# The expert products of the last two experts, each split into rounded and rest parts

**Profiler page.** One profiled execution on the slowest core, in us unless ns is written; L12 is line 12 of the kernel. 1 busy time (PEld: TensorE's weight loads), 2 busy tenths in 40 slices (PEclk: granted clock), 3 DMA queues, 4 the chain that ended last, 5 costly groups with the idle time before them and its releaser, 6 DMA issues.

```text
span 491.4 us, 8510 instructions
## 1 busy us (share of the span) xinstructions
PE 473.3 (96%) x3022; PEld 414.4 (84%) x3022; DVE 341.8 (70%) x1108; ACT 170.8 (35%) x354; POOL 137.3 (28%) x213
## 2 busy tenths in 40 slices
PE   7999999999999999999999999999999999999992
PEld 5878878788889899779989988998997899899871
DVE  5777777879888998999789779968966600400451
ACT  3577778723143111433223033322302331220340
POOL 5577877520220300151131112113112141010111
PEclk9899999999999999999999999999999999999996
DMA  8987783110360540092441045045105437000001
GB/s 258 297 257 249 254 260 111 34 33 0 147 229 0 205 171 1 2 336 82 167 167 64 5 176 215 23 169 169 59 5 199 192 119 279 0 23 0 1 21 43
DMA packets 30040, 61.75 MB, mean 126 GB/s; under 512 B 6576, under 2 KB 19760, under 8 KB 25904
## 3 DMA queue, kind: packets, MB, share of 16 engines
q0 software_dynamic: 6592, 39.85, 22.0%
q1 hardware_dynamic: 22544, 20.53, 13.3%
q10 hardware_dynamic: 864, 0.84, 0.6%
HBM read 54.93 MB, written 6.29 MB: 125 GB/s over the span
## 4 chain that ended last, share of the span: by engine, by line
PE 88%; DVE 5%; DMA 2%; issue 1%; ACT 1%; SPq 0%; POOL 0%; DVEq 0%; POOLq 0%
PE psum L1157 17%; PE psum L1174 14%; PE psum L1264 6%; PE psum L1239 5%; PE psum L1246 5%; PE psum L1240 4%; PE psum L1208 4%; PE psum L945 4%; PE psum L1209 4%; PE psum L954 4%; PE psum L1218 4%; PE psum L980 4%; PE psum L977 2%; PE psum L1106 2%; PE psum L1186 2%
## 5 line engine op out<-in xcount | busy, mean ns | idle before, releaser
L1174 PE MATMUL psum<-xs,w_sb 128*128 128x192 f32 x512 | 87.0, 328 | 0.0
L1157 PE MATMUL psum<-shared,w_sb 128*128 128x192 f32 x512 | 84.6, 326 | 0.1
L1157 PEld LDWEIGHTS psum<-shared,w_sb 128*128 128x128 f32 x512 | 83.4, 190 | 1.3 <-issue 0.8
L1174 PEld LDWEIGHTS psum<-xs,w_sb 128*128 128x128 f32 x512 | 83.0, 190 | 0.0
L1546 DVE TENSOR_SCALAR_CACHE_REDUCE key_wide<-keys,thr 128x1536 bf16<-128x1536 f32 x35 | 63.3, 1808 | 0.6
L694 POOL DMA_INDIRECT w_sb<-w,widx x32 | 31.5, 984 | 95.8 <-DVE widx L1639 65.5
L718 POOL TENSOR_TENSOR gain<-spread,cst 128x1 f32<-128x1 f32 x12 | 6.8, 564 | 163.3 <-DVE spread L1701 162.4
L1668 DVE TENSOR_TENSOR yT_lo<-psum,yT_hi 128x384 fp32r<-128x384 f32 x16 | 8.8, 554 | 52.0 <-ACT yT_hi L824 51.8
L1239 PE MATMUL psum<-wout_hi,turned_hi 128*128 128x512 f32 x96 | 38.6, 402 | 1.1 <-ACT turned_hi L824 1.1
L777 ACT ACTIVATE keys<-keys,nmax 128x184 f32<-128x184 f32 x96 | 37.3, 439 | 5.3 <-DVE nmax L1378 5.3
L1208 PE MATMUL psum<-win_hi,yT_hi 128*128 128x512 f32 x96 | 38.5, 401 | 0.0
(11 more groups left out here) (186 smaller groups left out, 848.5 us busy)
## 6 DMA issues: line engine op xcount, KB each, us to landing
shared<-vT SPq DMA_DIRECT2D x8, 384.0 KB, 6.3
shared<-v_main SPq DMA_DIRECT2D x8, 384.0 KB, 3.8
x_rows<-xs SPq DMA_DIRECT2D x8, 384.0 KB, 5.0
shared<-kT SPq DMA_DIRECT2D x7, 384.0 KB, 6.6
shared<-qT SPq DMA_DIRECT2D x7, 384.0 KB, 5.6
w_sb<-w_in SPq DMA_DIRECT2D x4, 512.0 KB, 5.1
w_sb<-w_out SPq DMA_DIRECT2D x8, 256.0 KB, 5.0
w_sb<-v_tail SPq DMA_DIRECT2D x16, 48.0 KB, 3.9
```

What stands on the lines that cost most here:

```text
L1157: mm = pe.matmul(turn[u % 2][:, i * CAP:(i + 1) * CAP], w1_sb[:, par, first:first + P], xT[:, c, :], start=(c == 0), stop=(c == KC - 1))
L1174: mm = pe.matmul(turn[u % 2][:, (d % 2) * CAP:(d % 2 + 1) * CAP], w2_sb[:, par, first:first + P], hT[:, c, :], start=(c == 0), stop=(c == ...
```

**Timings so far.**

| what | value |
|---|---|
| median of 3 runs | 491.75 us (491.6 to 494.04) |
| the profiled execution | 493.21 us, span 491.4 us |
| granted clock of TensorE, mean | 0.989 |
| PE busy | 473.3 us (96%) |
| DVE busy | 341.8 us (70%) |
| ACT busy | 170.8 us (35%) |
| chain that ended last | PE 88%, DVE 5%, DMA 2% |

**Computes.**

```python
def _moe_ref(x, w_gate, w1, w2) -> np.ndarray:
    N, D = x.shape                       # 1536, 512
    E = w_gate.shape[1]                  # 8
    cap = N // E                         # 192
    ...
    for e in range(E):
        mask = assigned == e
        h = np.maximum(x[mask] @ w1[e], 0.0)   # w1[e]: 512 x 1024
        out[mask] = h @ w2[e]                  # w2[e]: 1024 x 512
```

**Patch.** For experts 6 and 7 (`SPLIT`), both products use float32r parts. ACT rounds the weights into the other weight buffer, and DVE writes the rest in the place of the raw weights, in four pieces per matrix. Tokens and hidden values are kept as pairs, rounded and rest side by side (2 x 192 columns). Each product is then one matmul of the rounded weights with 384 columns and one of the rest weights with the 192 rounded columns; the two column sets of a result are added by DVE (`tensor_reduce`) into `pair_sum`, ACT makes the rounded part of that and DVE the rest. A hidden or y unit is one 128-row block, not two, so that these experts have 8 and 4 units where they had 4 and 2. The pair buffers lie over memory that is no longer used (`w1_split` is `w1_sb` seen as float32r, `x_pair` is `keys`, `h_first` is `xs`, `h_second` is `key_wide`). As the rounded weights of expert 6 lie in the buffers of expert 7, the gathers of expert 7 wait for expert 6's `hidden` and `product`. The gather of w2 for expert 6 goes ahead of its tokens, and slots, flags and row numbers of expert 7 are made within expert 6.

```diff
+SPLIT = (E - 2, E - 1)
+PIECES = 4
...
+def hidden_units(r):
+    return FC if r in SPLIT else FC // 2
+def y_units(r):
+    return KC if r in SPLIT else KC // 2
+def y_before(r):
+    return sum(y_units(i) for i in range(r))
...
+        def rounded(name, shape):
+            return nc.alloc_sbuf_tensor_at(name, shape, F32R, offset=(nc.sbuf_base + 31) // 32 * 32)
+        h_second = rounded("h_second", [P, FC // 2, 2, CAP])
         key_wide = sb("key_wide", [P, NT * P])
+        x_pair = rounded("x_pair", [P, KC, 2, CAP])
         keys = sb("keys", [P, N])
         neg = keys[:, 0:4 * COLS].rearrange("p (s h c) -> p s h c", s=2, h=2)
         nmax = sb("nmax", [P, 2, 2])
         prob = keys[:, 4 * COLS:4 * COLS + 2 * SCOLS].rearrange("p (s c) -> p s c", s=2)
         rden = sb("rden", [P, 2, 2])
+        h_first = rounded("h_first", [P, FC // 2, 2, CAP])
         xs = sb("xs", [P, LOOP_UN, P])
+        def h_pair(c):
+            return (h_first if c < FC // 2 else h_second)[:, c % (FC // 2), :, :]
         wg_sb = sb("wg_sb", [P, 2 * KC, E])
...
+        w1_split = rounded("w1_split", [P, 2, KC * FF])
         w1_sb = sb("w1_sb", [P, 2, KC * FF])
+        w2_split = rounded("w2_split", [P, 2, FC * DM])
         w2_sb = sb("w2_sb", [P, 2, FC * DM])
+        pair_sum = sb("pair_sum", [P, 2, CAP])
...
             def gather_w1(r):
-                gather_weights(r, w1, w1_sb, in_w1)
+                gather_weights(r, w1, w1_sb, in_w1, hidden_filled[r - 1] if r - 1 in SPLIT else y_filled[r - 2])
             def gather_w2(r):
-                gather_weights(r, w2, w2_sb, in_w2)
+                gather_weights(r, w2, w2_sb, in_w2, y_filled[r - 1] if r - 1 in SPLIT else y_filled[r - 2])
...
+                if r + 1 == SPLIT[0]:
+                    gather_w1(r + 1)
+                    gather_w2(r + 1)
...
+            def empty_split_tokens(r):
+                for i, (first, n) in enumerate(zip(slots_of(r), (HI, LO))):
+                    u = at["tokens", r] + i
+                    empty(u, x_pair[:, :, 0, first:first + n], turn[u % 2][:, 0:KC * n].rearrange("p (c n) -> p c n", c=KC))
+            def empty_split_hidden(r, f):
+                k = sum_unit[at["hidden", r] + f]
+                act.wait_ge(sum_ready, k)
+                act.activation(h_pair(f)[:, 0, :], pair_sum[:, k % 2, :], ACT.Relu).then_inc(unit_emptied, 1)
+            def empty_split_y(r, d):
+                first, k = (r % 2) * CAP, sum_unit[at["y", r, d]]
+                act.wait_ge(sum_ready, k)
+                act.activation(yT_hi[:, d, first:first + CAP], pair_sum[:, k % 2, :], ACT.Copy).then_inc(unit_emptied, 1)
+            def round_w1(r, pieces):
+                act.wait_ge(in_w1[r % 2], 32 * (r // 2 + 1))
+                act.wait_ge(unit_filled, hidden_filled[r - 1])
+                for j in pieces:
+                    act.activation(w1_split[:, 1 - r % 2, piece(j)], w1_sb[:, r % 2, piece(j)],
+                                   ACT.Copy).then_inc(w1_hi_ready, 1)
+            def round_w2(r, pieces):
+                act.wait_ge(in_w2[r % 2], 32 * (r // 2 + 1))
+                act.wait_ge(unit_filled, y_filled[r - 1])
+                for j in pieces:
+                    act.activation(w2_split[:, 1 - r % 2, piece(j)], w2_sb[:, r % 2, piece(j)],
+                                   ACT.Copy).then_inc(w2_hi_ready, 1)
...
+                for f in range(hidden_units(r)):
+                    if r in SPLIT:
+                        empty_split_hidden(r, f)
+                    else:
+                        empty_hidden(r, f)
                     if r == 0:
                         add_flags(1, 3 + f)
+                    if r == SPLIT[0] and f == 1:
+                        round_w2(r, range(3, 4))
+                    if r == SPLIT[1] and f in (1, 3):
+                        round_w2(r, range((f + 3) // 2, (f + 5) // 2))
                 if r == 0:
                     add_flags(1, STEPS - 1)
-                for d in range(KC // 2):
-                    empty_y(r, d)
+                for d in range(y_units(r)):
+                    if r in SPLIT:
+                        empty_split_y(r, d)
+                    else:
+                        empty_y(r, d)
                     if r != 1 and turns_keys(r, 2 * d + 1):
                         empty_keys(r + 2)
                 if r == 1:
                     empty_keys(3, range(2))
                     hidden_exp(0)
                     empty_keys(3, range(2, KEY_UNITS))
+                if r == SPLIT[0]:
+                    round_w1(r + 1, range(PIECES))
                 if r == 0:
                     empty_tokens(1)
                 for n in tiles_after(r):
+                    ahead = r + 1 == SPLIT[0] and n == tiles_after(r)[0]
                     if n >= 1:
                         empty_turned(n - 1)
                         if n == 1:
                             hidden_squares(0)
+                        if ahead:
+                            round_w1(r + 1, range(2))
                         hidden_exp(n)
+                        if ahead:
+                            round_w1(r + 1, range(2, PIECES))
+                        elif r + 1 == SPLIT[0]:
+                            round_w2(r + 1, range(2, 3))
                     if r and n == tiles_after(r)[-1] and r + 1 < E:
-                        empty_tokens(r + 1)
+                        if r + 1 in SPLIT:
+                            empty_split_tokens(r + 1)
+                        else:
+                            empty_tokens(r + 1)
+                        if r + 1 == SPLIT[1]:
+                            round_w2(r + 1, range(2))
                     if n >= 1:
                         empty_out(n - 1)
                     if 1 <= n < ROWS - 1:
                         hidden_squares(n)
+                    if ahead:
+                        round_w2(r + 1, range(2))
...
             def unit_free(u):
-                if u >= 2:
+                if u - 2 in sum_unit:
+                    pe.wait_ge(sum_ready, sum_unit[u - 2])
+                elif u >= 2:
                     pe.wait_ge(unit_emptied, u - 1)
                 if u - 2 in y_unit:
                     pe.wait_ge(y_lo_ready, y_unit[u - 2])
+                if u - 2 in x_unit:
+                    pe.wait_ge(x_lo_ready, x_unit[u - 2])
                 if u - 2 in norm_unit:
                     pe.wait_ge(turned_lo_ready, norm_unit[u - 2])
@@ -1176,111 +1286,56 @@
                 if d % 2:
                     mm.then_inc(unit_filled, 1)
...
+            def split_products(u, high, low, pair, first, last):
+                both = turn[u % 2][:, 0:2 * CAP]
+                if not last:
+                    pe.matmul(both, high, pair.rearrange("p s n -> p (s n)"), start=first, stop=False)
+                mm = pe.matmul(turn[u % 2][:, 0:CAP], low, pair[:, 0, :], start=False, stop=False)
+                if last:
+                    mm = pe.matmul(both, high, pair.rearrange("p s n -> p (s n)"), start=False, stop=True)
+                return mm
+            def hidden_split(r, f):
+                par, k = r % 2, SPLIT.index(r)
+                u = at["hidden", r] + f
+                if f == 0:
+                    pe.wait_ge(x_lo_ready, 2 * k + 2)
                 unit_free(u)
+                for c in range(KC):
+                    if f == 0:
+                        pe.wait_ge(w1_lo_ready, PIECES * k + c + 1)
+                    cols = slice(c * FF + f * P, c * FF + (f + 1) * P)
+                    mm = split_products(u, w1_split[:, 1 - par, cols], w1_split[:, par, cols], x_pair[:, c, :, :],
+                                        c == 0, c == KC - 1)
                 mm.then_inc(unit_filled, 1)
+            def product_split(r, d):
+                par, k = r % 2, SPLIT.index(r)
+                u = at["y", r, d]
+                unit_free(u)
                 for c in range(FC):
+                    if d == 0:
+                        pe.wait_ge(h_lo_ready, FC * k + c + 1)
+                        if c % 2 == 0:
+                            pe.wait_ge(w2_lo_ready, PIECES * k + c // 2 + 1)
+                    cols = slice(c * DM + d * P, c * DM + (d + 1) * P)
+                    mm = split_products(u, w2_split[:, 1 - par, cols], w2_split[:, par, cols], h_pair(c), c == 0, c == FC - 1)
+                mm.then_inc(unit_filled, 1)
+            def split_expert(r):
+                for f in range(FC):
+                    hidden_split(r, f)
+                for d in range(KC):
+                    product_split(r, d)
+                    if r == SPLIT[0] and d == 1:
+                        row_numbers(r + 1)
...
-                    if r + 1 == E - 2:
-                        row_numbers(E - 1)
                     dense_in(begun[1])
                     dense_out(begun[1] - 1, following=r + 1)
...
+            def split_x(r):
+                for i, (first, n) in enumerate(zip(slots_of(r), (HI, LO))):
```

(157 more changed lines are left out.)

21 lines of the change are left out of this document (9 added, 12 removed).

**After the run.** Run time stayed within half a per cent, down by 0.41%.

The kernel with the change takes 490.71 us (median of 14 runs, 489.23 to 491.8), the kernel before 491.73 us (14 runs beside them, 491.48 to 494.3). The ratio is 0.9959, with a 95% interval of 0.9942 to 0.9975: 2.0 us faster, with 1.2 to 2.9 us inside the interval. The forecast was 487.9 us. The ratio is that of the means (490.51 and 492.54 us); the medians alone differ by 1.0 us. Each kernel's times spread over some 2.5 us, with gaps: before, eight lie from 491.48 to 491.75 us and six from 493.42 to 494.3 us; with the change, six lie from 489.23 to 489.89 us and eight from 490.59 to 491.8 us. The two medians stand at different places in these groups, so the ratio is the better measure here.

What follows compares the result with a forecast made beforehand. TensorE was taken to bound the last two experts' stretch: 6.4 us gained by cheaper matmuls less 2.5 us of waits on DVE, about 4 us gained, gives 487.9 us, range 484.5 to 491.8.

Steps and rivals of the forecast that it cites:

- TensorE sets the end there: From `hidden` of expert 6 through both last experts' dense tiles, the chain of waits stays on TensorE; DVE stands idle 37.7 us.
- A pair of matmuls, one of 384 columns and one of 192, costs about 0.275 us: In both experts' products, each 0.325 us float32 matmul becomes a 0.275 us pair: 3.2 us less an expert, 6.4 us for both.
- Waits on DVE give back 2.5 us: In both experts, weight pieces, the tokens' rest before `hidden` and the sum before `dense_in` hold TensorE, 2.5 us in sum.
- The pieces between hidden units: Two or three 1024-column weight pieces, 1.2 us each on DVE, fall between hidden units, each holding TensorE about 0.5 us.
- The late gathers of expert 7 are in time: Expert 7's w1 gather starts near 406 us and is done, with rounding and rests, near 420 us, before needed near 427 us.
- The way to the other side: Expert 7's w1 lands late, DVE's sums outlast TensorE's hidden units; 5 us more of waits, 494 us; slower given 0.10.

**Why the forecast was right in direction and half right in size.**

The main cause of the measured outcome: split operands shorten each of the four expert products from 10.40 us to 9.12 us where TensorE does not wait, 5.1 us in all, and waits on DVE's added work (at the head of `dense_in` on DVE and then ACT) give back 3.4 us of it. So 1.7 us stay in the changed stretches of the traces, against 2.0 us by the ratio of all runs (0.9959, interval 0.9942 to 0.9975).

- *TensorE sets the end there.* Right. Everything that shortened its waits in these stretches shortened the time.
- *A pair of matmuls, one of 384 columns and one of 192, costs about 0.275 us, so 6.4 us are gained.* This term was too high by a quarter of what it yields. The forecast had the right two parts, 0.17 us for 384 columns and a floor of 0.11 us for 192, whose sum is 0.28 us, and then took a value below it without a reason. The pair measured 0.285 us. With 128 columns in place of 192 it stayed 0.285 us; as three matmuls of 192 columns the work took 0.335 us; with 384 columns in both it took 0.35 us. That is 5.1 us and not 6.4 us.
- *Waits on DVE give back 2.5 us.* The second mis-sized term: 3.4 us came back. The items that the forecast named (0.5 us for each of two or three pieces of weights, 0.3 to 0.5 us each for the rest of the tokens and the sum ahead of `dense_in`, for two experts) add up to between 2.2 and 3.5 us, and 2.5 us was taken. Measured, the three pieces between hidden units cost 0.58, 0.65 and 0.80 us, 2.0 us together; the two heads of `dense_in` 0.45 to 0.49 us each, as forecast; the rest of the tokens nothing. Not foreseen were 0.35 us in the second and third hidden unit of expert 7, behind the two pieces that DVE had still to make when `hidden` began, and 0.1 us where the row numbers interrupt a product.
- *The pieces between hidden units are the largest part.* Right, and shown: with these three rests left out, TensorE's work unchanged, `hidden` of expert 6 fell from 9.70 to 9.13 us and that of expert 7 from 10.91 to 9.47 us, and 1.97 us came off. The sum's length counts too: with a copy of 0.36 us in place of the sum of 0.56 us, 1.57 us came off with all pieces in place. ACT's rounding, on which DVE waits in its order, plays a small part in the change (DVE idle for 0.26 us ahead of the last piece) and a large one as soon as a piece is asked for earlier: cut into halves, the first behind the second unit, `hidden` of expert 7 stayed at 10.99 us with DVE idle for 1.11 us behind ACT. With one rounding moved ahead and the halves spread evenly it fell to 9.56 us.
- *The late gathers of expert 7 are in time.* Right: w1's rests ended near 419.6 us and `hidden` began at 426.3 us, and no wait of TensorE names a gather. The margin of w2 was small: it landed 0.7 us before ACT came to round it. The rest of the tokens became a wait of 1.4 us only in a version that put pieces of w2 ahead of it on DVE.
- *The way to the other side*, DVE's sums outlasting TensorE's hidden units with 5 us more of waits: the mechanism is there, with 0.9 us more than the forecast's 2.5 us. The change turned into a loss when the three pieces were made by GpSimd: the kernel took 498.51 us.

So the direction and the mechanism were forecast; of the 3.9 us forecast, 1.3 us were lost by the price of the pair and 0.9 us by the waits.

A lesson on comparing single profiles: the two profiled spans differ by 3.8 us, and 2.0 us of them arose before any changed code, 1.55 us of these in one stretch of 3.41 us at half clock. Read alone they would have confirmed the forecast of 3.9 us.

What stays open: what lowers TensorE's granted clock for such a stretch in some executions and not in others. The traces show that it happens and what it costs, not why. Open too is what the floor of 0.11 us is made of.

The best version found keeps the change and adds three things. ACT rounds three of the four pieces of expert 7's w2 ahead of its hidden units. DVE makes the remaining rests in halves of 512 columns, one every second unit. `dense_in` waits for each block of y where it needs it. With the gate of one tile also put behind `hidden` of expert 7, and the token rows of expert 7 one unit earlier, it took 487.05 us, ratio 0.9895 (0.9874 to 0.9916) to the kernel before; these last two are worth little (the three things alone add up to 2.70 of the 2.84 us).

**What to carry to other kernels.**

Price a split product by its matmuls, not its columns: a narrow matmul of a pair cost 0.11 us here with 128 or 192 columns, so put the two uses of the same weights side by side in one wide matmul, and expect no gain from narrowing the other. When a second engine must keep up with units of about 1 us through two buffers, the length of the longest single operation between two units counts, and so does an in-order wait on a third engine; cut such work into pieces that fit a unit's slack, and have their inputs ready before. Wait for each block at the matmul that reads it, not for the last block at the first. Before comparing two profiles, look for stretches at half clock in each: one of 3.4 us was as large as the effect looked for.

**What the runs showed of the hardware.**

- A float32r matmul on a 128x128 block took 0.11 us start to start with 128 or 192 columns, 0.175 us with 384 and 0.227 us with 512, at a granted clock of 1.00 (2.4 GHz). With 192 columns the next matmul on the same block came after the same 0.11 us. Bf16 matmuls of 2 columns on a 128x128 block came 0.025 us apart.
- A 1024-column float32 subtraction took 2.38 us on GpSimd and 1.22 us on DVE, and a DVE operation with two operands in SBUF stood still beside it (2.77 us in place of 0.35 us).
- TensorE's granted clock fell to 0.50 (1.2 GHz) for 3.41 us in the trace of the kernel before, and TensorE fell 1.55 us behind in it. With the three pieces on GpSimd it fell twice in the studied stretch, for 3.41 and 6.82 us, around the end of waits of TensorE of 1.7 and 4.0 us; pairs then took twice as long, 0.53 us in place of 0.285 us.
- Between DVE and GpSimd it also works the other way: GpSimd's issue of the w2 gather took 1.77 and 1.96 us while DVE made the rests of w1 (414.96 to 419.6 us), where 0.96 us is usual. In the version that issued it ahead of them it took 0.96 us:

```profile
415.25 1.77 POOL L740 DMA_INDIRECT w_sb<-w,widx  x1 [0.30 <-issue]
417.32 1.96 POOL L740 DMA_INDIRECT w_sb<-w,widx  x1 [0.30 <-issue]
```

```profile
413.76 0.96 POOL L740 DMA_INDIRECT w_sb<-w,widx  x1 [2.01 <-issue]
```
